# An attention, expert and Mish chain: the gate computation and its matrix product moved one slot later

### What is the reference?

```python
# q, k, v: 4 batches x 8 heads x 576 x 64
scores = q @ k.T / sqrt(64)
scores = where(scores >= max(scores) - tau, scores, -1e9)
x = softmax(scores) @ v                      # -> 2304 tokens x 512

logits = normalize(x) @ normalize(expert_emb).T / moe_tau   # 8 experts
idx = argmax(logits, axis=1)
probs = exp(logits - max); probs /= probs.sum() + 1e-9
for e in range(8):                            # w1: 512x1024, w2: 1024x512
    m = idx == e
    y[m] = probs[m, e] * (relu(x[m] @ w1[e]) @ w2[e])

h = y @ w_in                                  # 2304 x 2048
out = (h * tanh(softplus(h))) @ w_out         # 2304 x 512
```

### What was edited?

Five edits. (1) ScalarE's exponential for the gates comes behind its first slot instead of ahead of it. (2) TensorE's 18 gate matmuls come behind the whole of slot 1 (that is behind `m1(1)`, the transposes of slot 2, `m2(0)` and the hidden transposes of slot 1) instead of between the transposes of slot 1's rows and the hidden transposes of slot 0. (3) VectorE computes the norms, logits and gates behind slot 0's work, and `slot_gates` and `result(0)` behind slot 1's. (4) `result(0)` therefore follows slot 1's `htl` instead of preceding it. (5) GpSimd issues all four 1 MB loads of expert 0's weights in the attention's unit 2, instead of one each in units 2, 4, 6 and 8.

```diff
--- before.py
+++ after.py
@@ -529,8 +529,9 @@
             for i in range(BODY):
                 threshold(b, i)
                 row_sums(b, i)
-                if b == 0 and i in (2, 4, 6, 8):
-                    load_quarter(0, 0, i // 2 - 1)
+                if unit(b, i) == 2:
+                    for q in range(QUARTERS):
+                        load_quarter(0, 0, q)
                 for c in range(CH_E):
                     if unit(b, i) == low_after(c):
                         low_chunk(0, 0, 1, c)
@@ -807,10 +808,10 @@
             act.wait_ge(y_ready, i + 1)
             act.dma_start(ys[bass.ds(i * P, P), :], yo[:, :]).then_inc(y_stored, 16)
 
+        high_x(0)
+        slot(0, True, False)
         act.wait_ge(gate_in, 1)
         act.activation(lg3[:, :, :], lg2[:, :, :], ACT.Exp).then_inc(gate_exp, 1)
-        high_x(0)
-        slot(0, True, False)
         with act.Fori(1, SLOTS - 1) as i:
             slot(i, False, False)
         slot(SLOTS - 1, False, True)
@@ -1073,20 +1074,21 @@
         t_x(0)
         m1(0, expert_of(0))
         t_x(1)
+        t_h(0)
+
+        def slot(i):
+            m1(i, expert_of(i))
+            t_x(i + 1)
+            m2(i - 1, expert_of(i - 1))
+            t_h(i)
+
+        slot(1)
         pe.wait_ge(gsel_ready, 1)
         for t in range(NT):
             m = pe.matmul(ps[:, GS0:GS0 + 3 * SLOTS], sel[:, t, :], gsel[:, t, :, :].rearrange("p a s -> p (a s)"),
                           start=t == 0, stop=t == NT - 1)
         m.then_inc(g_mm, 1)
-        t_h(0)
-
-        def slot(i):
-            m1(i, expert_of(i))
-            t_x(i + 1)
-            m2(i - 1, expert_of(i - 1))
-            t_h(i)
-
-        for i in range(1, SLOTS - 1):
+        for i in range(2, SLOTS - 1):
             slot(i)
         m1(SLOTS - 1, expert_of(SLOTS - 1))
         m2(SLOTS - 2, expert_of(SLOTS - 2))
@@ -1334,15 +1336,12 @@
                                  ALU.add).then_inc(placed, 1)
         dve.tensor_copy(pos_i[:, :], posf[:, :])
 
-        def gate_logits():
+        def gates():
 
             dve.wait_ge(gate_ln, 2)
             norm_recip(sqx[:, :], nr0[:, :], nr1[:, :], nr2[:, :], rn[:, :])
             dve.tensor_tensor(lg2[:, :, :], lg[:, :, :], rn[:, :].unsqueeze(2).to_broadcast([P, NT, E]),
                               ALU.mult).then_inc(gate_in, 1)
-
-        def gates():
-
             dve.wait_ge(gate_exp, 1)
             link(dve.tensor_reduce(lsum[:, :], lg3[:, :, :], AX.X, ALU.add))
             link(dve.tensor_scalar(lsum[:, :], lsum[:, :], 1e-9, None, ALU.add))
@@ -1382,9 +1381,7 @@
         def slot(i, first, last):
             if not last:
                 low_x(i + 1)
-            if first:
-                slot_gates()
-            else:
+            if not first and not (isinstance(i, int) and i == 1):
                 result(i - 1)
             for h in range(2):
                 dve.wait_ge(hth_ready, 2 * i + h + 1)
@@ -1392,11 +1389,13 @@
                                   ps[:, 512 * (3 + h):512 * (4 + h)].rearrange("p (k t) -> p k t", k=4),
                                   hth[:, 4 * h:4 * h + 4, :].bitcast(F32), ALU.subtract).then_inc(htl_ready, 1)
 
-        gate_logits()
         low_x(0)
+        slot(0, True, False)
         gates()
-        slot(0, True, False)
-        with dve.Fori(1, SLOTS - 1) as i:
+        slot(1, False, False)
+        slot_gates()
+        result(0)
+        with dve.Fori(2, SLOTS - 1) as i:
             slot(i, False, False)
         slot(SLOTS - 1, False, True)
         result(SLOTS - 1)
```

More of the change, by code:

```diff
@@ L1075, in _ @@
         t_x(1)
[L1076 to L1080, removed]
         t_h(0)
@@ L1087, in slot @@
             t_h(i)
-        for i in range(1, SLOTS - 1):
+        slot(1)
+        pe.wait_ge(gsel_ready, 1)
+        for t in range(NT):
+            m = pe.matmul(ps[:, GS0:GS0 + 3 * SLOTS], sel[:, t, :], gsel[:, t, :, :].rearrange("p a s -> p (a s)"),
+                          start=t == 0, stop=t == NT - 1)
+        m.then_inc(g_mm, 1)
+        for i in range(2, SLOTS - 1):
             slot(i)
```

### Where does the old version spend its time?

How to read it: one execution, slowest core, us unless ns; L and a number is a source line. 1 busy time by engine, 2 the same in 40 slices (tenths; PEclk the granted TensorE clock), 3 DMA queues, 4 the chain that set the end, 5 groups by cost and what they waited for, 6 DMA issues and landing times.

```text
span 1120.0 us, 21556 instructions
## 1 busy us (share of the span) xinstructions
PE 1047.5 (94%) x6536; PEld 870.4 (78%) x6536; DVE 630.6 (56%) x1477; ACT 508.5 (45%) x1035; POOL 580.5 (52%) x680
## 2 busy tenths in 40 slices
PE   7999999999994997999999995799999999999998
PEld 5776777777763886888888884688999999998997
DVE  6878878787846221121222212567767676676664
ACT  4666767666644221122222211355554545455553
POOL 3333333333335777777770602885656556565554
PEclk9999999999995999899999997999999999999999
DMA  4642414322355788989971814600101001010000
GB/s 117 175 117 80 116 51 118 89 78 79 100 165 158 240 261 244 306 283 308 302 243 47 274 50 131 179 29 2 57 1 57 1 12 45 0 56 0 29 1 29
DMA packets 102628, 129.62 MB, mean 116 GB/s; under 512 B 39520, under 2 KB 56928, under 8 KB 102048
## 3 DMA queue, kind: packets, MB, share of 16 engines
q1 hardware_dynamic: 78912, 68.39, 20.1%
q0 software_dynamic: 18880, 53.22, 15.5%
q10 hardware_dynamic: 4768, 7.15, 1.8%
HBM read 112.74 MB, written 15.99 MB: 115 GB/s over the span
## 4 chain that ended last, share of the span: by engine, by line
PE 54%; POOL 8%; DMA 5%; issue 3%; DVE 1%; ACT 1%; POOLq 0%; DVEq 0%; SPq 0%; ACTq 0%
PE ps L1030 16%; PE ps L1029 16%; PE ps L1028 16%; DMA stage<-w 3%; POOL wl L552 3%; POOL woutl L552 1%; PE ps L1054 1%; DMA wh<-w 1%; PE ps L968 1%; DMA wouth<-w_out 1%; POOL mg L664 1%; POOL wh L563 1%; POOL xs_near L589 1%; PE ps L1024 1%; POOL xs_far L589 1%
## 5 line engine op out<-in xcount | busy, mean ns | idle before, releaser
L552 POOL TENSOR_TENSOR wl<-stage,wh 128x512 fp32r<-128x512 f32 x128 | 161.9, 1288 | 61.9 <-DMA stage<-w 53.5
L664 POOL TENSOR_TENSOR mg<-mw,mr 128x384 f32<-128x384 f32 x96 | 118.6, 1236 | 75.2 <-DVE mr L1436 75.1
L709 ACT ACTIVATE ex<-sc,rmin 128x576 f32<-128x576 f32 x144 | 111.5, 775 | 91.8 <-DVE sc L1213 91.3
L1028 PE MATMUL ps<-yth,winh 128*128 128x384 f32 x384 | 132.1, 344 | 8.3 <-DVE mw L1424 8.3
L668 POOL TENSOR_TENSOR gl<-mg,gh 128x384 fp32r<-128x384 f32 x96 | 97.6, 1016 | 76.8 <-ACT gh L840 76.8
L1213 DVE TENSOR_SCALAR_CACHE_REDUCE sc<-ps,nscale 128x576 f32<-128x576 f32 x144 | 117.0, 814 | 25.9 <-PE ps L883 21.2
L1030 PE MATMUL ps<-yth,winl 128*128 128x384 f32 x384 | 130.0, 339 | 0.0
L1029 PE MATMUL ps<-ytl,winh 128*128 128x384 f32 x384 | 129.7, 338 | 0.0
L518 POOL TENSOR_SCALAR thr<-rmin,taup 128x1 f32<-128x1 f32 x144 | 66.9, 465 | 100.3 <-DVE sc L1213 99.3
L1030 PE MATMUL ps<-wouth,gl 128*128 128x512 f32 x288 | 114.2, 397 | 0.0
L1029 PE MATMUL ps<-woutl,gh 128*128 128x512 f32 x288 | 113.9, 396 | 0.0
(11 more groups left out here) (201 smaller groups left out, 2425.2 us busy)
## 6 DMA issues: line engine op xcount, KB each, us to landing
wh<-w POOLq DMA_DIRECT2D x32, 1024.0 KB, 9.3
stage<-w SPq DMA_DIRECT2D x128, 256.0 KB, 4.8
y_sorted<-yo ACTq DMA_DIRECT2D x25, 256.0 KB, 3.8
q_t<-qT SPq DMA_DIRECT2D x16, 288.0 KB, 2.8
k_t<-kT SPq DMA_DIRECT2D x16, 288.0 KB, 3.0
vb<-v SPq DMA_DIRECT2D x16, 288.0 KB, 3.4
out<-os SPq DMA_DIRECT2D x18, 256.0 KB, 3.2
stage<-w_in SPq DMA_DIRECT2D x16, 256.0 KB, 3.1
```

The costliest lines, as they stand in the source:

```text
L552: g.tensor_tensor(dst, raw, src.bitcast(F32), ALU.subtract).then_inc(w_split, 1)
L664: g.tensor_tensor(mg[:, f % 2, :], mw[:, f % 2, :], mr[:, f % 2, :], ALU.mult).then_inc(g_done, 1)
L709: act.activation(ex[:, i % 2, t * S:(t + 1) * S], sc[:, i % 2, t * S:(t + 1) * S], ACT.Exp, bias=rmin[:, i % 2, t:t + 1], scale=-1.0).then ...
L1028: pe.matmul(out_, lhs_h, rhs_h, start=start, stop=False)
```

### How fast was the old version?

| | us |
|---|---|
| median of 3 runs | 1121.6 (1118.14 to 1124.13) |
| the profiled execution: its own time / its span | 1121.6 / 1120.0 |
| TensorE busy / GpSimd busy / VectorE busy | 1047.5 (94%) / 580.5 (52%) / 630.6 (56%) |
| mean granted TensorE clock, share of full speed | 0.977 |

### What was predicted before the run?

GpSimd's chain of gathers and weight work was taken to bound the kernel from the first gather to 477 us, TensorE behind that; 1121.6 + 11.1 (late signal) + 0.5 (four loads) = 1133.2 us, predicted 1133, between 1127.5 and 1136.5.

### Did it help?

The kernel now needs 1.2% more time.

| | before | after |
|---|---|---|
| median, us | 1122.13 (4 runs, 1118.14 to 1124.13) | 1134.95 (4 runs, 1133.91 to 1137.09) |
| the profiled execution: its own time / its span | 1121.6 / 1120.0 | 1136.64 / 1135.0 |
| TensorE / GpSimd / VectorE busy | 1047.5 / 580.5 / 630.6 | 1050.4 / 580.4 / 630.5 |
| mean granted TensorE clock | 0.977 | 0.974 |

The ratio is 1.0121, with a 95% interval of 1.009 to 1.0153: the kernel became slower, by 12.8 us between the medians. GpSimd and VectorE are as busy as before to 0.1 us and TensorE is 2.9 us busier, so nearly all of the loss is waiting.

What follows compares the result with a forecast made beforehand.

Steps and rivals of the forecast that it cites:

- The wait: GpSimd ahead of its sixteenth gather: the signal comes behind slot 1's subtractions, gather at about 382.5 us, 11.1 us late.
- The rival that would have ended the time "not slower": Weights of experts 1 to 4: transfers set the pace, gathers' backlog drains, burst free; about 1120 us; no separate chance given.
- expert 1's second product: On TensorE: some of the 11 us that it should wait in full comes earlier, here; no separate size.
- The moved work: Gate matmuls (0.82 us) mostly fill a wait for the relu; first slot's rows come too late for exponential or norms to delay.
- the four loads together: GpSimd in attention's unit 2: held about 3 us, thresholds some 2 us late, 0.5 us charged after the lookahead.

### Why was the prediction right?

The forecast was that the kernel would become slower, to 1133 us (1127.5 to 1136.5), because the signal that GpSimd waits for ahead of its sixteenth gather comes a slot later. It took 1134.95 us against 1122.13.

- **The main cause, shown.** GpSimd runs its program in order. Its wait for `gates_kept` stands in front of five gathers and of all the weight work of experts 1 to 4, and the gates' result was put behind slot 1's work. GpSimd idled 12.28 us where it had idled 0.30, and everything behind was as late. Adding only a wait of nearly that length (11.45 us) to the old kernel took it from 1122.0 to 1134.1 us; moving only the wait, with the five gathers behind it, further down GpSimd's program in the new one brought it from 1134.95 to 1124.7 us. The Trainium skill says, in "TensorE: Matmul & The Clock Gate", section "Architectural detail", that GpSimd's queue is strictly first in, first out (for each of its cores), and TensorE's pulls only weight loads ahead; the trace agrees: no GpSimd operation ran in those 12.28 us, and once past the wait the queued loads and the first four subtractions followed the gathers without a pause.
- **The wait was sized well.** The forecast had the gates in place at 382.3 us and the gather at 382.5, 11.1 us late. With the 3.75 us by which attention was late taken off, `gslot` ended at 385.93 - 3.75 = 382.2 and the gather started at 386.70 - 3.75 = 382.95: 11.56 us. The missing 0.5 us is mostly the step from signal to gather, 0.77 us and not 0.2.
- **Idle time was not made up for.** The rival that would have ended the time "not slower" had the transfers set the pace of the weights. They do fill waits, but the gap did not shrink them: GpSimd waited 28.2 us for `stage` from 345 to 500 us before, and 31.7 us in the stretch 15.3 us later after. The transfers can't run ahead: SyncE refills a stage buffer only once GpSimd has used it up, and issued no such load between 360 and 395.77 us; the loads of `wh` are issued by the waiting engine itself. The DMA engines were 0.13 busy in the gap, against 0.81 in the same stretch of work before. The table of windows of the kernel after says so (stretch, length, then busy time and number of instructions of PE, PEld, DVE, ACT and POOL, clock, DMA share, GB/s), the idle stretch first:

```profile
374.40:386.70 12.30, 12.04 (x74) 10.09 (x74) 6.47 (x18) 2.81 (x5) 0.02 (x1) 1.00 0.13 41
386.70:400.00 13.30, 13.30 (x66) 11.06 (x65) 2.75 (x5) 2.81 (x5) 11.56 (x11) 1.00 0.79 255
```

and for the kernel before:

```profile
371.40:384.00 12.60, 12.60 (x64) 10.51 (x63) 2.73 (x4) 2.81 (x5) 11.38 (x11) 1.00 0.81 246
```

TensorE was busy for 12.04 of those 12.30 us, which makes the gap look harmless: its price appeared only 23 to 106 us later, as three waits of 3.36, 9.65 and 4.94 us, 17.95 us in all where the kernel before has 7.02 + 1.41 = 8.43. One of them, in expert 1's second product, the prediction had named.
- **The moved work was rightly priced at nothing.** The exponential, the gate matmuls and VectorE's gate operations cost nothing by their new place that the runs can show: the new kernel with the four loads put back and the old kernel with the wait alone took 1134.55 and 1134.14 us.
- **The step that was mis-sized: the four loads together, charged at 0.5 us "after the lookahead".** Done alone, they hold GpSimd for 3.25 us, put the thresholds behind them 2.1 us further back in the trace, and raise the median time by 3.1 us (1.8 to 5.8). The chain from threshold to mask to product has no slack in the first units, and TensorE, 95% busy through the rest of attention (247.3 of 260 us from 60 to 320 us), does not catch up: the first gather, 320 us on, was still 2.63 us late. With 2.1 for 0.5 and 11.56 for 11.1 the sum is 1121.6 + 13.7 = 1135.3 us.
- **What the profile of after has too much.** Its first load of `wh` starts 1.56 us later than before's, though the program is the same up to there. Of this 0.90 us is there from the first scores on: TensorE's first wait for a `q_d` transfer was 1.53 us in place of 0.70, and 0.53 to 0.82 us in all five other profiles, so it belongs to the one execution. The other 0.66 us came in unit 2, whose eight score matmuls took 2.10 us where they took 1.24 before. They took 1.92 and 2.20 us in the two other kernels with the four loads together, and 1.24 and 1.45 us in the two other kernels without; no run shows whether that is chance or belongs to the change. The 0.90 us are a part of why the spans differ by 15.0 and the medians by 12.8.
- **Left open.** Whether the two parts add up exactly. The kernel with the gates moved and the loads put back took 12.5 us more than the old one, the old one with the four loads together 3.1 us more, and with both it was 12.8; the intervals are wider than the difference.

### What carries over to other kernels?

In an in-order engine a wait is paid by everything behind it: before moving work "off the critical path", list who waits for its result and what stands behind that wait, above all where the wait is only for memory to be free. An engine that prefetches for the engine that sets the time can be on the path even while that engine is fully busy: here GpSimd's 12 idle us, with its buffers full, were lost for good. Put such a wait as far down the program as its consumer allows; here TensorE first read a row of slot 15 at 543.7 us in the old kernel, over 170 us behind its gather, and moving the wait down, with its gathers, bought back 10 us.

### What did the runs show of the hardware?

Whether a pause of TensorE costs clock as well was not a matter of its length alone. In the kernel before a pause of 1.79 us in the last slot was followed by five matmuls at full clock and then seven at half clock (0.63 us each in the record, started 0.43 us apart instead of 0.23; granted clock 0.50 from 676.3 to 679.3 us):

```profile
674.58 0.49 PE L1028 MATMUL ps<-wh,hth 128*128 x1 [1.79 <-DVE htl L1391]
...
676.71 0.63 PE L1029 MATMUL ps<-wl,hth 128*128 x1
677.14 0.63 PE L1030 MATMUL ps<-wh,htl 128*128 x1
```

The same pause, 1.79 us in each of the five other profiles, had no such matmuls behind it, as in the kernel after (granted clock 1.00 from 691.3 to 698 us):

```profile
691.38 0.49 PE L1029 MATMUL ps<-wh,hth 128*128 x1 [1.79 <-DVE htl L1388]
691.71 0.45 PE L1030 MATMUL ps<-wl,hth 128*128 x1
692.00 0.40 PE L1031 MATMUL ps<-wh,htl 128*128 x1
```

That is 1.6 us which the kernel after wins back: it requests the last stage's first weights 16.79 us later than before (628.62 for 611.83) and starts that stage's first gather 15.16 us later (700.86 for 685.70). It had lost 1.3 us earlier: behind its pause of 4.94 us the matmuls ran at half clock, behind before's 1.41 us at that place they did not. Nor did the clock always fall at once: behind the kernel after's pause of 3.36 us three matmuls ran at full clock before it fell (granted clock 0.50 from 410.5 to 413 us), while with the wait alone, behind one of 4.29 us, the first matmul was already slow. In the kernel after with its wait moved down, a pause of 2.32 us had no slow matmul behind it. The step behind the pause of 1.79 us, the same in all six profiles, can't be charged to the change; whether the half clock behind the longer waits is a part of its price, one profile of each kernel can't say.
